# Weight tiles of the split products placed 32 bytes past a multiple of 64 bytes in SBUF

## What was changed

The weight tiles `wab`, `W`, `early`, `late`, `first` and `w2` start 32 bytes later in relation to a multiple of 64 bytes. The streamed tiles `xs`, `h`, `x0`, `x1` and `ab` start at the same remainder as before. `Pb0` and `w2_raw`, which lie in the place of `W_lo`, move by 32 bytes with it. No instruction is added or removed.

```diff
@@ -95,6 +95,8 @@
         base = (nc.sbuf_base + 31) // 32 * 32
         size_of = lambda shape: (int(np.prod(shape[1:])) * 4 + 31) // 32 * 32
         top = [base]
+        LINE, MOVING, WEIGHTS = 64, 0, 32
+        behind = lambda at, by: (at - by + LINE - 1) // LINE * LINE + by
 
         def sb(name, shape, dt=f32, at=None):
             if at is None:
@@ -109,19 +111,20 @@
 
         x2_at = top[0]
         x2 = sb("x2", [P, KD, TOK])
-        wab_at = top[0]
+        top[0] = wab_at = behind(top[0], WEIGHTS)
         wab_hi = sb("wab_hi", [P, 2, KD, F], f32r)
         wab_lo = sb("wab_lo", [P, 2, KD, F], f32r)
         W_at = top[0]
         W_hi = sb("W_hi", [P, NF, D], f32r)
         W_lo_at = top[0]
         W_lo = sb("W_lo", [P, NF, D], f32r)
-        x1_at = top[0]
+        w2_at = top[0] = behind(top[0], WEIGHTS)
+        top[0] = behind(top[0], MOVING)
         x1 = sb("x1", [P, 2, KD, CT], f32r)
         ab = sb("ab", [P, 2, CT])
         ab_hi = sb("ab_hi", [P, 2, CT], f32r)
         ab_lo = sb("ab_lo", [P, 2, CT], f32r)
-        x1_end = top[0]
+        x1_end = top[0] = behind(max(top[0], w2_at + size_of([P, W2_RING, 2, D])), 0)
         const_sb = sb("const_sb", [P, P + SUB + 2])
         ident = const_sb[:, 0:P]
         ident32 = const_sb[:, P:P + SUB]
@@ -184,6 +187,7 @@
         rowmax, allmax, negmax = (sbs(n, [P, 1]) for n in ("rowmax", "allmax", "negmax"))
         rsum, rden, rinv = (sbs(n, [P, NTT]) for n in ("rsum", "rden", "rinv"))
         csum, cden, cinv = (sbs(n, [P, E]) for n in ("csum", "cden", "cinv"))
+        spot[0] = behind(spot[0], MOVING)
         xs_hi = sbs("xs_hi", [P, NP, TW], f32r)
         xs_at = spot[0]
         xs_lo = sbs("xs_lo", [P, NP, TW], f32r)
@@ -191,6 +195,7 @@
         xw_at = spot[0]
         xw = sbs("xw", [P, TW])
         w2_first = sb("w2_first", [P, D], at=xw_at)
+        spot[0] = behind(spot[0], WEIGHTS)
         early = sbs("early", [P, 2, EARLY, P], f32r)
         end_of(made_at)
         staged = sb("staged", [P, 2, D], at=made_at)
@@ -210,11 +215,11 @@
         spot = [W_lo_at + 2 * size_of([P, D])]
         Pb0 = sbs("Pb0", [P, 2, TW])
         w2_raw = sbs("w2_raw", [P, 3, D])
-        end_of(x1_at)
-        spot = [x1_at]
+        end_of(w2_at)
+        spot = [w2_at]
         w2 = sbs("w2", [P, W2_RING, 2, D], f32r)
         end_of(x1_end)
-        spot = [wab_at]
+        spot = [behind(wab_at, MOVING)]
         h_hi = sbs("h_hi", [P, 6, TW], f32r)
         h_lo = sbs("h_lo", [P, 6, TW], f32r)
         tb = sbs("tb", [P, 7, TW])
```

## The computation

```python
for t in range(S):                                   # 4 x 8 heads of 48, S = 768
    cur = einsum('bhd,bhe->bhde', u[None] * kt, vt)
    y[:, :, t] = einsum('bhd,bhde->bhe', rt, state + cur)
    state = wt[:, :, :, None] * state + einsum('bhd,bhe->bhde', kt, vt)
...
x = (((x @ w1) * (x @ w2)) @ w3) @ w_out             # 3072 x 384
...
Pr = exp(x @ w_gate - max)                           # then 8 rounds of row and column scaling
for e in range(8):
    out += Pr[:, e:e+1] * (np.maximum(x @ w1[e], 0.0) @ w2[e])
```

## The kernel as it stood

| what | before |
|---|---|
| median of the timed runs | 2049.49 us |
| profiled execution, its span | 2045.0 us |
| TensorE matmul busy | 2011.7 us, 98% |
| TensorE weight load busy | 1673.3 us, 82% |
| VectorE / ScalarE / GpSimd busy | 66% / 39% / 29% |
| share of TensorE in the chain of waits that ended last | 92% |
| granted TensorE clock | full in every slice |

### Profiler output for the unedited kernel

How to read it: one execution, slowest core, us unless ns; L and a number is a source line. 1 busy time by engine, 2 the same in 40 slices (tenths; PEclk the granted TensorE clock), 3 DMA queues, 4 the chain that set the end, 5 groups by cost and what they waited for, 6 DMA issues and landing times.

```text
span 2045.0 us, 40259 instructions
## 1 busy us (share of the span) xinstructions
PE 2011.7 (98%) x16048; PEld 1673.3 (82%) x16048; DVE 1352.6 (66%) x2123; ACT 792.5 (39%) x1454; POOL 601.2 (29%) x873
## 2 busy tenths in 40 slices
PE   7999999999999999999999999999999999999999
PEld 5699999999887778878878888888877888888887
DVE  4677777773786777776685566655677555566556
ACT  4545555554434333333343333333334333333322
POOL 2466776770574777770120000000020000000000
PEclk9999999999999999999999999999999999999999
DMA  9443443330277676775434444444444354444432
GB/s 221 103 124 100 117 126 104 112 102 21 102 247 247 228 259 233 266 253 175 165 135 146 150 162 142 145 157 135 151 142 134 132 172 149 148 152 137 160 133 96
DMA packets 118521, 316.11 MB, mean 155 GB/s; under 512 B 11856, under 2 KB 45552, under 8 KB 118336
## 3 DMA queue, kind: packets, MB, share of 16 engines
q1 hardware_dynamic: 102432, 259.07, 39.0%
q0 software_dynamic: 14944, 53.68, 7.6%
q10 hardware_dynamic: 960, 0.79, 0.2%
HBM read 239.87 MB, written 71.27 MB: 152 GB/s over the span
## 4 chain that ended last, share of the span: by engine, by line
PE 92%; DVE 3%; issue 2%; ACT 2%; DMA 0%; SPq 0%; POOL 0%; DVEq 0%; ACTq 0%
PE ps L1596 23%; PE ps L1598 23%; PE ps L1597 23%; PE ps L1400 5%; PE ps L1401 4%; PE ps L1402 4%; PE ps L1473 3%; PE ps L1423 2%; PE ps L1512 1%; PE ps L1514 1%; DVE xs_lo L1098 1%; PE ps L1495 1%; DVE tb L1323 1%; DVE tb L1286 0%; PE ps L1435 0%
## 5 line engine op out<-in xcount | busy, mean ns | idle before, releaser
L1013 ACT ACTIVATE h_hi<-tb 128x512 fp32r<-128x512 f32 x378 | 238.9, 632 | 610.1 <-DVE tb L1323 565.4
L1596 PE MATMUL ps<-h_hi,w 128*128 128x512 f32 x1152 | 454.5, 395 | 0.8 <-DVE h_lo L1291 0.6
L1598 PE MATMUL ps<-h_hi,w 128*128 128x512 f32 x1152 | 455.1, 395 | 0.0
L1597 PE MATMUL ps<-h_lo,w 128*128 128x512 f32 x1152 | 454.1, 394 | 0.0
L813 ACT ACTIVATE tb<-ps 128x512 f32<-128x512 f32 x378 | 225.2, 596 | 353.5 <-PE ps L1598 344.9
L1291 DVE SCALAR_TENSOR_TENSOR h_lo<-tb,h_hi 128x512 fp32r<-128x512 f32 x382 | 273.3, 742 | 83.8 <-ACT h_hi L1013 81.0
L1282 DVE TENSOR_TENSOR tb<-tb,ps 128x512 f32<-128x512 f32 x252 | 172.2, 685 | 184.0 <-PE ps L1598 183.8
L1286 DVE TENSOR_TENSOR tb<-ps,tb 128x512 f32<-128x512 f32 x252 | 172.8, 687 | 180.9 <-PE ps L1598 180.4
L1323 DVE SCALAR_TENSOR_TENSOR tb<-tb,Pb 128x512 f32<-128x512 f32 x348 | 257.8, 741 | 25.0 <-DVE tb L1286 0.9
L1596 PEld LDWEIGHTS ps<-h_hi,w 128*128 128x128 f32 x1152 | 216.2, 188 | 53.4 <-issue 3.2
L1597 PEld LDWEIGHTS ps<-h_lo,w 128*128 128x128 f32 x1152 | 217.3, 189 | 50.8
(11 more groups left out here) (158 smaller groups left out, 3281.7 us busy)
## 6 DMA issues: line engine op xcount, KB each, us to landing
early<-w_rows SPq DMA_DIRECT2D x63, 1024.0 KB, 5.5
late<-w_rows SPq DMA_DIRECT2D x63, 896.0 KB, 5.2
w<-w_rows SPq DMA_DIRECT2D x128, 384.0 KB, 4.3
w_rows<-batch POOLq DMA_DIRECT2D x105, 384.0 KB, 3.5
w_rows<-w SPq DMA_DIRECT2D x64, 384.0 KB, 3.1
Pb<-p_rows SPq DMA_DIRECT2D x24, 512.0 KB, 6.0
w_raw<-w POOLq DMA_DIRECT2D x16, 576.0 KB, 6.2
w_raw<-w SPq DMA_DIRECT2D x16, 576.0 KB, 6.1
```

What stands on the lines that cost most here:

```text
L1013: nc.scalar.activation(h_hi[:, slot_of(G, b), :], tb[:, t_of(G, b), :], ACT.Relu).then_inc(h_hi_made, 1)
L1596: mm(o, w_hi, x_hi, start=start, stop=False, skip_group_check=True)
L1597: mm(o, w_hi, x_lo, start=False, stop=False, skip_group_check=True)
L1598: return mm(o, w_lo, x_hi, start=False, stop=stop, skip_group_check=True)
```

## Measured

The kernel needs nearly the same time, 0.43% more.

The changed kernel takes 2058.85 us, the median of 4 runs (2056.37 to 2059.05), beside 2049.31 us before (now the median of 4 runs as well). The ratio is 1.0043, with a 95% interval of 1.0031 to 1.0054: slower by 9.5 us.

What follows compares the result with a forecast made beforehand. TensorE, with 92% of the chain of waits, was taken as the bound; 14.0 us from the second stage and 1.9 from `W` made 15.9 off 2049.5, so 2033.6, stated as 2035 us, range 2019 to 2051.

Steps and rivals of the forecast that it cites:

- TensorE bounds the second stage, so what each matmul gains or loses comes off the end: Second stage: TensorE never stands still, a matmul costs 230.9 ns, and any saving per weight load and matmul shortens the total.
- Different remainders of weights and stream save about 2.2 ns per matmul: Read from first-stage units, applied to 6345 split products of the second stage: 2.2 ns each, 14.0 us in all.
- Even units lose as much as odd ones gain: First-stage products of `wab`: odd units gain, even units, with both tiles now 32 bytes past, lose as much.
- `W` gives 1.9 us at the end: First stage: the 864 matmuls of `W` with `ab` get different remainders and save 1.9 us.
- The other side that was named: Weight loads starting 32 bytes past touch one more 64-byte piece, 2 ns for each of some 6345: 2062 us; slower had chance 0.13.

## Review

### Why the prediction was wrong

**The main cause.** The kernel became 9.5 us slower because the starts of the 512-column matmuls in the second stage came 233.3 instead of 232.1 ns apart. Summed over that stage the starts took 8.5 us more. What changed their pace is where in SBUF the weights of that stage lie in relation to the streamed data and the working tiles that moved with it. With those weights alone put back beside their streams the kernel took 2051.76 us (ratio to before 1.0008, interval 0.9998 to 1.0017), and the distance of starts was 232.0 ns. It is not the place itself: with all tiles that TensorE reads moved by 64 bytes, or all by 32, the mean distance stayed at 232.1 ns, 98 to 99% of the starts from 1030 us on came as in the kernel before, within 1 ns (28% in the changed kernel), and the times were 2051.02 and 2049.26 us.

All layouts, by how far the weights lie above their stream in remainders of 128 bytes. Each ratio is to the kernel before on the same chip:

| `w2`, `late`, `early` | ns from start to start | time, us | ratio |
|---|---|---|---|
| 0, 0, 0 (before) | 232.1 | 2049.31 | 1 |
| 0, 0, 0, all moved by 32 | 232.1 | 2049.26 | 0.9996 |
| 0, 0, 0, all moved by 64 | 232.1 | 2051.02 | 1.0009 |
| 0, 0, 0, with the changed first stage | 232.0 | 2051.76 | 1.0008 |
| 96, 0, 0 | 232.6 | 2052.5 | 1.0015 |
| 0, 96, 0 | 231.2 | 2045.71 | 0.9993 |
| 96, 96, 96 | 232.3 | 2048.81 | 1.0006 |
| 64, 64, 64 | 231.5 | 2044.4 | 0.9979 |
| 96, 96, 32 (the change) | 233.3 | 2058.85 | 1.0043 |
| 32, 32, 32 | 233.5 | 2060.56 | 1.0052 |

**"TensorE bounds the second stage, so what each matmul gains or loses comes off the end"**: right. The longer starts did arrive at the end, 8.5 us of 9.5. Two readings beside it were a little off. TensorE does stand still there, for 16.4 us in the kernel before, most of it in the first supertile. And 230.9 ns per matmul counts 24 small ones of 128 columns in the window; the starts of 512-column matmuls are 232.1 ns apart.

**"Different remainders of weights and stream save about 2.2 ns per matmul"**: right for the 256-column matmuls from which it was read. In the first stage `W` went from 119.5 to 117.3 ns and the odd units from 119.3 to 117.1. The step that failed is carrying this number over to 6345 matmuls with 512 columns, which were to give 14.0 of the 15.9 us. They lost 1.3 ns each instead, the 8.5 us. The trace before had no 512-column product with unequal remainders, and no row of it bore on them. The step also took 64 bytes as the period. That is too short even with 256 columns: with the weights 32 above the stream, in remainders of 128, `W` took 119.5 ns, as with equal ones, and with the weights 32 below it took 117.1 to 117.3.

**"Even units lose as much as odd ones gain"**: wrong in size. They went from 117.0 to 117.6 ns, a loss of 0.6 against a gain of 2.2. The period of 64 bytes was wrong here too: by remainders of 128 their weights went from 96 above the stream to 64 above it, and not to equal ones. In the layout where these did become equal (`x0` and all weight tiles at 32), the even units took 118.9 ns.

**"`W` gives 1.9 us at the end"**: not borne out. In the profiled execution the starts of the first stage came to 2.3 us less, and the waits there to 2.5 us more. The waits are partly for VectorE, as this line of the changed kernel's waits from 60 to 545 us shows (us in total, times, longest): 1.7 us for VectorE's low part `ab_lo`, where the kernel before waited 0.9 us for it.

```profile
PE ps L1405 <- DVE ab_lo L1103: 1.7, 4, 0.8
```

One execution can't settle so small a term. The waits ahead of the 1001st matmul, which comes before the first product of `wab`, range from 16.0 to 20.0 us over the layouts without any order in them. Behind it the layouts fall into two groups. From the 1001st matmul to the first of the second stage, the five with a quick `W` (117.1 to 117.6 ns) take 470.1 to 471.1 us, and the five others (119.3 to 119.5 ns) take 471.0 to 472.7 us. The means are 1.2 us apart, where the starts alone differ by 2.9 us. So a part comes through, and longer waits take the rest (11.9 to 12.9 us beside 10.4 to 11.1): in that stage quicker matmuls are not worth their sum. The total does not resolve it. With the second-stage weights put back the kernel took 1.0008 of before, within the noise, and its profiled execution was already 3.1 us behind at the 1001st matmul.

**The other side that was named**, a weight read that starts 32 bytes past a multiple of 64 and touches one more piece, at 2062 us: the time came near, the mechanism is refuted. With all tiles 32 bytes further all weights start that way, and the kernel took 2049.26 us.

**The parts do not add up.** With `late` alone moved, `early` and `w2`, which had not moved against their own streams, became quicker by 1.6 and 1.2 ns. With `w2` alone moved, `early` became quicker by 1.4 ns and `late` slower by 0.9. The traces show that the pace is carried along the row of starts. Take a stretch of 24 starts that uses `early` and `w2` alone and begins 8 starts after the last matmul with `late`; the schedule has 24 such stretches after 1030 us. It takes 5.627 us with all tiles moved by 64 bytes, and in the median 5.520 us with `late` moved besides. It is not the refilling of `late` by DMA: at the end of the stretch that has landed for 0.9 us or more, and the last start within a product of `early` there still takes 236 ns in one kernel and, in the median, 227 in the other. After six matmuls with `w2` in a row both kernels have 227 ns. In 16 other places, where three small matmuls of 128 columns stand between the last `late` and the first `early`, moving `late` changes the 24 starts by 0.012 us only, against 0.107. So what came before leaves a timing behind that the regular order then repeats, until some irregular place ends it; which places do so was not worked out.

**What stays open.** That the weight reads and the stream get into each other's way is the explanation that fits, but no run measured it by itself. In every layout the working tiles `tb` and most of `Pb` moved together with the streams, so that the runs do not tell whether it is the streams or these tiles to which the weights' distance counts. `early` alone was not moved either, so its share in the loss is only inferred: the change and the 96, 96, 96 layout differ, by remainders of 128, in `early` alone, and by 1.0 ns a start. Distances beyond 128 bytes differ between these two as well. About 1 us of the 9.5 is not accounted for. The profiled executions differ by 12.2 us, but single executions spread before any product of the moved weights: the kernel before and three layouts whose second stage has its pattern (all tiles moved by 32, by 64, and the second-stage weights put back) reach the 1001st of the 16,048 matmuls at 71.0, 69.7, 71.3 and 74.2 us.

### What to carry to other kernels

When a split or packed product keeps TensorE busy without a break, moving tiles against one another by 32 to 64 bytes can shift the time by some tenths of a per cent: here by 0.5% upward and 0.2% downward, from 2044 to 2061 us. It has to be tried on the chip with the whole layout, as the effects of single tiles did not add up. Don't carry a per-matmul saving from one shape to another; first find a row of the shape that makes up the sum. To compare two kernels with one instruction order, pick the same two instructions in both timelines: their distance shows half a per cent that the share of busy time, 98% in both, hides. Where single effects are as small as the spread of the totals, cut the row of instructions at a fixed number, and compare the parts.

### What the runs showed of the hardware

At full clock, the distance from one start to the next depends on how far the tiles lie apart, and it repeats to the nanosecond. In the kernel before, from 1030 us on, over 99% of the distances between 512-column starts lie from 224 to 238 ns, and one place of the schedule mostly varies by 1 ns at the most from one round of 102 starts to the next. A common move of all tiles that TensorE reads, by 32 or by 64 bytes, changes none of it there. It is no property of two tiles alone: the same start within a product of `early`, with the same neighbours, takes 236 ns in one part of a round and 227 in another, and with `late` alone moved it takes 227 ns in both.

The Trainium skill, in "TensorE: Matmul & The Clock Gate", section "Step-by-step: what each phase is for", states that TensorE has two independent SBUF read ports, and that "Loading the next tile's weights doesn't steal SBUF read bandwidth from the running matmul." The runs here measured no bandwidth. But the place of the weights is not without effect on the running matmuls: the same instructions take 829.4 to 837.3 us for 3600 matmuls, by nothing but where the tiles lie. Whether the two reads disturb each other is not shown.

The Trainium skill, in "TensorE: Matmul & The Clock Gate", section "Back-to-back issue gap", gives N/2.4 + 2.5 ns for the isolated gap between matmuls at full clock, which is about 216 ns for 512 columns and, by an estimate from that formula, 109 ns for 256. This case has no matmul without a weight load of its own. With one for every matmul the rows here have 224 ns at the least and 232 on average for 512, and 117 to 119 ns for 256.
